# The order of the last transfers that SyncE issues between two stages of a kernel

## The edit

Only the end of SyncE's list changes. The two loads `cw41` and `ca42` move back, and one row-wise store `sr30` moves forward among the column-wise stores. What is transferred and what every transfer waits for stay the same.

```diff
         "lq30 sr10 sr11 sr12 lv30 sr13 lv31 pw30 pw31 pr30 pr31 pw32 pr32 pw33 lv32 pw34 pr33 pr34 pw35 lv33 pw36 "
         "pr35 pr36 pw37 pw38 lv34 pr37 pr38 cx40 cx41 st20 st21 cx42 st22 sr20 sr21 sr22 st23 sr23 cx43 ca40 cw40 "
-        "ca41 cw41 st30 st31 st32 st33 ca42 sr30 sr31 sr32 sr33").split()
+        "ca41 st30 st31 sr30 st32 cw41 st33 sr31 sr32 sr33 ca42").split()
```

## The program it belongs to

```python
def _moe2_ref(x, w_tok1, w_tok2, w_ch1, w_ch2):     # x: 4 x 576 x 512
    xt = x.transpose(0, 2, 1)
    h = np.maximum(xt @ w_tok1, 0.0) @ w_tok2
    u = x + h.transpose(0, 2, 1)                    # "u2" in the kernel
    h2 = np.maximum(u @ w_ch1, 0.0) @ w_ch2         # 512 -> 1536 -> 512
    return u + h2
```

## The kernel as it stood

| what | us |
|---|---|
| time, median of 3 runs | 651.06 (650.93 to 651.27) |
| the profiled execution | 650.93, span 649.1 |
| PE busy | 634.7 (98% of the span) |
| DVE busy | 446.1 (69%) |
| ACT busy | 300.3 (46%) |
| POOL busy | 141.6 (22%) |
| granted clock of TensorE, mean | 0.999 |

### One profiled run, no edit

One profiled execution on the slowest core, in us unless ns is written; L12 is line 12 of the kernel. 1 busy time (PEld: TensorE's weight loads), 2 busy tenths in 40 slices (PEclk: granted clock), 3 DMA queues, 4 the chain that ended last, 5 costly groups with the idle time before them and its releaser, 6 DMA issues.

```text
span 649.1 us, 11528 instructions
## 1 busy us (share of the span) xinstructions
PE 634.7 (98%) x3901; PEld 587.3 (90%) x3901; DVE 446.1 (69%) x1078; ACT 300.3 (46%) x738; POOL 141.6 (22%) x238
## 2 busy tenths in 40 slices
PE   5899999999999999999999999999999999999997
PEld 5799999999998999989999998899888898889886
DVE  4987987677876778756576755776656775755534
ACT  4866446443563344753346234453334454243331
POOL 3561437531234311353019300000000000000000
PEclk9999999999999999999999999999999999999999
DMA  9957054586345882357430273242522422422412
GB/s 209 254 99 153 24 141 133 118 178 122 99 117 131 175 138 83 105 135 185 105 97 2 100 176 127 79 154 95 203 91 66 137 92 65 163 65 66 163 33 97
DMA packets 190873, 77.49 MB, mean 119 GB/s; under 512 B 127328, under 2 KB 177056, under 8 KB 190816
## 3 DMA queue, kind: packets, MB, share of 16 engines
q1 hardware_dynamic: 190816, 76.76, 45.4%
HBM read 55.49 MB, written 21.23 MB: 118 GB/s over the span
## 4 chain that ended last, share of the span: by engine, by line
PE 92%; DVE 2%; DMA 2%; ACT 1%; issue 1%; POOL 1%; SPq 0%; DVEq 0%; POOLq 0%; ACTq 0%
PE ps L1333 66%; PE ps L1434 13%; PE ps L1403 5%; PE ps L1373 5%; DMA front<-in_moe_w_ch_dram 2%; PE ps L1503 1%; PE ps L1352 1%; PE ps L1449 1%; PE ps L1448 1%; ACT att L779 1%; DVE front L1235 1%; DVE att L1026 0%; PE ps L1422 0%; PE ps L1383 0%; DMA out_dram<-front 0%
## 5 line engine op out<-in xcount | busy, mean ns | idle before, releaser
L1333 PE MATMUL ps<-arena 128*128 128x512 f32 (+2 forms) x2052 | 386.0, 341 | 0.2 <-ACT xT L910 0.2
L1333 PEld LDWEIGHTS ps<-arena 128*128 128x128 f32 x2052 | 328.4, 188 | 29.9 <-issue 0.6
L1333 PE MATMUL ps<-att_r,arena 128*128 128x384 f32 x504 | 101.3, 336 | 1.4 <-ACT xT L910 1.4
L1333 PEld LDWEIGHTS ps<-att_r,arena 128*128 128x128 f32 x504 | 89.9, 188 | 9.1 <-issue 2.2
L1434 PE MATMUL ps<-arena 128*128 128x288 f32 (+1 forms) x560 | 89.3, 315 | 0.0
L1434 PEld LDWEIGHTS ps<-arena 128*128 128x128 f32 x560 | 80.5, 188 | 4.0
L700 POOL TENSOR_SCALAR att<-att,rinv 128x128 f32<-128x128 f32 x144 | 53.3, 388 | 112.0 <-DVE rinv L1037 112.0
L799 ACT ACTIVATE att<-att,nmax 128x128 f32<-128x128 f32 x144 | 55.9, 391 | 29.1 <-DVE nmax L1026 28.8
L910 ACT ACTIVATE xT<-ps 128x384 f32<-128x384 f32 x54 | 26.4, 489 | 49.0 <-PE ps L1333 49.0
L1211 DVE TENSOR_TENSOR arena<-front,arena 128x1792 fp32r<-128x1792 f32 x16 | 32.4, 2025 | 16.1 <-ACT arena L902 16.0
L1026 DVE CUSTOM_DVE_ANT_0 att<-ps,mask 128x128 f32<-128x128 f32 x144 | 33.2, 286 | 12.4 <-PE ps L1373 11.6
(11 more groups left out here) (112 smaller groups left out, 682.0 us busy)
## 6 DMA issues: line engine op xcount, KB each, us to landing
front<-in_moe_w_ch_dram SPq DMA_DIRECT2D x18, 512.0 KB, 5.1
prob_blocks<-att SPq DMA_DIRECT2D x27, 256.0 KB, 2.5
att<-prob_blocks SPq DMA_DIRECT2D x108, 64.0 KB, 2.0
u_scratch<-uy SPq DMA_DIRECT2D x16, 288.0 KB, 3.0
front<-in_moe_w_ch_dram SPq DMA_DIRECT2D x18, 256.0 KB, 2.9
front<-in_moe_w_ch_dram SPq DMA_DIRECT2D x36, 128.0 KB, 3.4
early<-u_rows SPq DMA_DIRECT2D x18, 256.0 KB, 6.0
att<-in_v_dram SPq DMA_DIRECT2D x16, 256.0 KB, 3.7
```

The costliest lines, as they stand in the source:

```text
L1333: ins = pe.matmul(dst, w[a], x[c], start=first and n == 0, stop=last and n == 2, skip_group_check=True)
```

## Measured

Slower: a run takes 1.8% more time than it did.

The changed kernel takes 663.72 us (661.97 to 664.28) against 651.06 us before: by the two medians it is 12.7 us slower. The ratio, taken over the repeated executions, is 1.0183, 95% interval 1.0167 to 1.0201, which on 651.06 us makes 11.9 us. The profiled execution took 664.28 us, with a span of 662.5 us; that of before had 649.1 us.

The account below looks back on a forecast made before the run. The prediction took TensorE, 98% busy, to bound the epilogue: a new 9.9 us wait less the old 1.37 us gave 8.5 us net, plus 0.7 us for the clock, on 651.06 us. It forecast 660.3 us, from 657.3 to 663.5.

Parts of the forecast that it names:

- Which transfer decides, and where TensorE would stop: Epilogue, unit 1: the late unit 2 weights hold TensorE at the sixth product, behind ScalarE's copy; new wait 9.9 us.
- The chain from the weights to TensorE, 3.81 us: Unit 1: from weights in use at about 385.9 to the sixth product at about 389.7, 3.81 us.
- The issue of the twelve last row stores, 6.8 us: End of SyncE's list: twelve stores ahead of unit 2's weights take 6.8 us, so these are issued at about 380.9.
- the moved output weights: Unit 1's output weights, now issued near 373, still come before ScalarE reaches them.
- The flight of the weights, from issue to first use, 5.0 us: Unit 2's weights: issued at about 380.9, in use at about 385.9; before, 4.98 us.
- The case that the prediction named for no loss: Row stores leave much faster than 0.57 us each, weights land by 377.3: 651.0 us; chance of within 0.2% 0.03.
- The wait of unit 2: TensorE in unit 2: the old 1.37 us wait goes, as the set behind it no longer meets late TensorE work.
- The clock: TensorE's granted clock may fall during the long rest, adding up to 3 us; 0.7 us put for it.
- The sum: Whole kernel: 8.5 us net from the waits and 0.7 us for the clock, giving 660.3 us.

## Afterwards

### Why the prediction was right, and which of its terms were off

The channel layers run in units of seven first products each, and each unit needs its own set of first-layer weights. The main cause of the longer time is the late landing of the set for unit 2, which SyncE now loads behind all the row stores. In the changed kernel SyncE issues this set 15.24 us after TensorE began unit 1, in the kernel before 1.15 us after; TensorE then waits 11.62 us at the sixth first product of unit 1, where it did not wait at all. With only these weights moved last in the kernel before, the time rose by 1.4%; with every other move kept and these weights issued first, the wait of unit 1 was gone and the time rose by 0.35%. The change as a whole costs 1.83% by the ratio; the medians are 663.72 and 651.06 us.

- **Which transfer decides, and where TensorE would stop.** The prediction named the weights of unit 2, and the copy behind their rounding in ScalarE's order as what TensorE would wait for. That held: the trace names this copy (L910) as what ended the 11.62 us. With the rounding and sums moved to the end of unit 1, the same late weights caused no wait in unit 1 and one of 9.43 us at the first product of unit 2.
- **The chain from the weights to TensorE, 3.81 us.** It measured 3.81 us (388.79 to 392.60). Before, the weights were in use 6.13 us after unit 1 began, and the sixth product stood 11.50 us after, so there was a slack of 1.56 us; after, they were in use at 19.47 us. The delay of 13.34 us less the slack is the 11.78 us by which the sixth product came later.
- **The issue of the twelve last row stores, 6.8 us.** This term was too small: they took 9.3 us (7.09 and 2.20). The 6.8 us are those of the first twelve of the sixteen stores; the last twelve, the ones that count here, took 7.1 us in the kernel before (374.22 to 381.28). The other 2.2 us came with the half megabyte of unit 1's output weights, which the change puts closer ahead of them. With these weights put back to their old place, eight of the stores took 4.88 us instead of 7.09, all twelve 7.1, and TensorE's wait fell to 9.04 us. The prediction had asked of the moved output weights only whether they would be late themselves, and they were not; what they did was slow the stores that stood between them and the weights of unit 2.
- **The flight of the weights, from issue to first use, 5.0 us.** It was 4.23 us, 0.75 us shorter. So the sixth product came 11.8 us later (by its distance from the start of the unit) instead of 9.9: the issue stood 2.6 us further back, nearly all of it from the stores, and the flight was 0.75 less. The case that the prediction named for no loss, weights landed by 377.3 us, did not come about: they were in use at 388.79.
- **The wait of unit 2.** It was said to go, worth 1.37 us. It went; unit 2 reached its sixth product 1.53 us sooner after its first (11.51 us, before 13.04). The weights of unit 3, on which it hangs, left 1.11 us after unit 2 began before (385.04, 383.93), right behind the data of the second group, and in the changed kernel 0.50 us ahead of it (397.88, 398.38). Their buffer comes free with unit 1's seventh product, and that came so late that the data was already in.
- **The clock.** It was priced at 0.7 us, as a chance of up to 3. The granted clock did fall, from 1.00 to 0.50, and the sixth product with the two second products behind it took 4.02 instead of 2.43 us: 1.59 us.
- **The sum.** 8.5 and 0.7 were forecast, 9.2 us; 12.7 us were measured. The terms above give 11.78 and 1.59 less 1.53, or 11.8 us, close to the 11.9 us that the ratio makes. The forecast was short by 2.6 us for the issue and 0.9 us for the clock, and the flight, set 0.75 us too long, hid a part of that. The two profiled executions also differ by 1.06 us before the changed transfers come, where all engines' lists are the same: 0.77 us of it stand 21 us into the traces already (the same matmuls start at 20.60 and 21.37). This offset moves from run to run (unit 1 began between 368.26 and 371.20 us in the traces taken), and the change is not its cause. The median of 663.72 us stands 0.2 us above the top of the range, 663.5; the ratio of 1.0183, put on the 651.06 us of before, gives 663.0 us, inside it.

What the other two moves, the early row store and the late output weights, cost beyond the landing of these weights is small: with the weights issued first, unit 2 waits 2.88 instead of 1.37 us since the row stores end later, and the clock dips once more. How the two moves share this rest was not tried. It also stays open why the output weights slowed the row stores: in the kernel before, the half megabyte of unit 2's first-layer weights went directly ahead of them, and twelve took no more than 6.81 us.

### What to carry to other kernels

Where one engine issues all transfers in a fixed order, ask of every entry moved back when its data is first used and what stands behind that use in the other engines' lists; the slack here was 1.6 us and the delay 13.3 us. Do not take over the issue time of the stores that it now stands behind from the old order: the same eight took 4.88 us, or 7.09 us with half a megabyte more just ahead of them. A wait long enough to lower TensorE's clock costs its own length and, in the six kernels where that happened, 1.5 to 2.5 us more in the products behind it.

### What the runs showed of the hardware that was not expected

- **Issuing itself got slower with more data just ahead.** Eight row stores of 72 KB took SyncE 4.88 us, or 0.6 us each, without the half megabyte of output weights just ahead of them, and 7.09 us with it. In the chain of the changed kernel single issues stand at up to 1.81 us, where most take 0.5:

```profile
376.47 1.08 SPq L593
...
377.59 1.81 SPq L593
...
379.44 1.10 SPq L593
```

- **Row stores keep the DMA engines busy and move little.** In the changed kernel, in the stretch 380.97 to 384.00, they had 0.83 of the engines' time at 132 GB/s, while the weights and data from 388.00 to 392.60 had 0.97 at 315 GB/s. Their pieces are 128 bytes (32 values of 4 bytes). The Trainium skill ("DMA: Bandwidth & Descriptors", Specifications) asks for at least 512 bytes for full rate, and these rows agree, though the second stretch holds loads and not stores.
- **A wait of 2.88 us was followed by the lower clock.** In the kernel with the weights issued first it ended at 400.63, the clock was 0.90 in the stretch from 400 to 402 and 0.50 from 402 to 404, with TensorE already at work again. The wait of 1.37 us in the kernel before was followed by no such fall. In the six executions of the kernel with the weights first, the one with a mean clock of 0.999 was the fastest, at 652.70 us, the others, at 0.994 to 0.997, took 654.70 to 656.66 us.
